# First batch: single slots with five folded by TensorE, w_out's remainders on POOL, and mid_row stored before the wait for um

**Trace summary.** How to read it: one execution, slowest core, us unless ns; L and a number is a source line. 1 busy time by engine, 2 the same in 40 slices (tenths; PEclk the granted TensorE clock), 3 DMA queues, 4 the chain that set the end, 5 groups by cost and what they waited for, 6 DMA issues and landing times.

```text
span 851.5 us, 10120 instructions
## 1 busy us (share of the span) xinstructions
PE 840.2 (99%) x3848; PEld 693.7 (81%) x3848; DVE 437.3 (51%) x659; ACT 431.7 (51%) x477; POOL 540.0 (63%) x304
## 2 busy tenths in 40 slices
PE   7999999999999999999999999999999999999998
PEld 5578878888878788887878888888888888888998
DVE  5574544555445445554535544555544555545553
ACT  2565455454555455445454555544555544554553
POOL 1089977557997646898755555556655566556554
PEclk9999999999999999999999999999999999999999
DMA  8851031224103114202220200150300200100101
GB/s 299 247 173 52 1 108 47 60 87 155 44 15 131 42 53 151 85 25 53 103 60 25 87 1 1 50 169 1 112 1 0 97 1 0 50 1 1 50 0 38
DMA packets 36318, 56.98 MB, mean 67 GB/s; under 512 B 5565, under 2 KB 17997, under 8 KB 36269
## 3 DMA queue, kind: packets, MB, share of 16 engines
q1 hardware_dynamic: 34686, 54.24, 19.9%
q10 hardware_dynamic: 1584, 2.10, 0.7%
HBM read 33.14 MB, written 23.18 MB: 66 GB/s over the span
## 4 chain that ended last, share of the span: by engine, by line
PE 94%; DMA 3%; DVE 1%; issue 1%; ACT 1%; SPq 0%; DVEq 0%
PE acc L543 20%; PE acc L545 20%; PE acc L549 20%; PE ring L510 10%; PE ring L511 10%; PE ring L512 10%; PE ring L505 2%; PE ring L470 2%; DMA xin<-x_dev 1%; DMA a_scr<-a_first 1%; DMA w_mid<-mid_row 0%; PE ring L492 0%; DVE base L793 0%; DMA e_mid<-w_mid 0%; DVE h L798 0%
## 5 line engine op out<-in xcount | busy, mean ns | idle before, releaser
L426 POOL TENSOR_TENSOR g_lo<-g,g_hi 128x1024 fp32r<-128x1024 f32 (+1 forms) x192 | 453.5, 2362 | 289.1 <-ACT g_hi L689 288.0
L687 ACT ACTIVATE g<-h 128x1024 f32<-128x1024 f32 (+1 forms) x192 | 200.2, 1043 | 377.3 <-DVE h L798 375.9
L793 DVE SCALAR_TENSOR_TENSOR base<-u_mid,e_mid,ring 128x512 f32<-128x512 f32 (+1 forms) x192 | 141.3, 736 | 325.4 <-PE ring L512 323.5
L549 PE MATMUL acc<-g_lo,wo_hi 128*128 128x512 f32 (+1 forms) x768 | 296.0, 385 | 0.0
L545 PE MATMUL acc<-g_hi,wo_lo 128*128 128x512 f32 (+1 forms) x768 | 295.9, 385 | 0.0
L543 PE MATMUL acc<-g_hi,wo_hi 128*128 128x512 f32 (+1 forms) x768 | 295.8, 385 | 0.0
L689 ACT ACTIVATE g_hi<-h 128x1024 fp32r<-128x1024 f32 (+1 forms) x192 | 197.0, 1026 | 0.3 <-PE acc L549 0.2
L549 PEld LDWEIGHTS acc<-g_lo,wo_hi 128*128 128x128 f32 x768 | 144.2, 188 | 27.6 <-POOL g_lo L426 0.2
L543 PEld LDWEIGHTS acc<-g_hi,wo_hi 128*128 128x128 f32 x768 | 144.2, 188 | 27.3
L545 PEld LDWEIGHTS acc<-g_hi,wo_lo 128*128 128x128 f32 x768 | 144.2, 188 | 27.2
L797 DVE TENSOR_TENSOR h<-base,ring 128x512 f32<-128x512 f32 (+1 forms) x192 | 129.9, 677 | 6.6
(11 more groups left out here) (57 smaller groups left out, 431.3 us busy)
## 6 DMA issues: line engine op xcount, KB each, us to landing
xin<-x_dev SPq DMA_DIRECT2D x28, 512.0 KB, 6.0
out_t<-out_sb SPq DMA_DIRECT2D x44, 256.0 KB, 2.8
a_in<-a_scr SPq DMA_DIRECT2D x48, 128.0 KB, 2.4
far<-uv SPq DMA_DIRECT2D x16, 240.5 KB, 2.7
uv<-far SPq DMA_DIRECT2D x3, 1024.0 KB, 8.0
a_scr<-a_out SPq DMA_DIRECT2D x6, 480.0 KB
a_scr<-a_out SPq DMA_DIRECT2D x6, 360.0 KB
u_mid<-mid_rows SPq DMA_DIRECT2D x8, 256.0 KB, 4.5
```

The source lines that it names most:

```text
L426: nc.gpsimd.tensor_tensor(g_lo[n % LAG][:, :, w], g[:, r % 2, :, w], g_hi[n % LAG][:, :, w].bitcast(f32), ALU.subtract).then_inc(g_lo_read ...
L549: end = nc.tensor.matmul(acc[:, a, cols], wo_hi[:, f, w], g_lo[n % LAG][:, s, cols], start=False, stop=f == FB - 1)
L687: nc.scalar.activation(g[:, r % 2, :, w], h[:, r % 2, :, w], ACT.Silu)
L793: nc.vector.scalar_tensor_tensor(base[:, r % 2, w], u_mid[j][:, w], e_mid[:, f:f + 1], ring[:, half, 0, w], ALU.mult, ALU.add).then_inc(ba ...
```

**Starting point.**

- time, median of 3: 853.99 us
- time of the profiled execution: 853.63 us
- its span: 851.5 us
- PE busy: 840.2 us, 99%
- DVE, ACT, POOL busy: 437.3, 431.7, 540.0 us
- mean granted TensorE clock: 1.00
- chain that ended last: PE 94%, DMA 3%, DVE 1%, issue 1%, ACT 1%

**Computes.**

```python
def reference(x, w_in, w_out):              # x (4, 3008, 256), w_in (256, 2048), w_out (2048, 256)
    X = np.fft.fft(np.fft.fft(x, axis=1), axis=2).real.astype(np.float32)
    h = X.reshape(12032, 256) @ w_in
    g = h * (1 / (1 + np.exp(-h)))
    return (g @ w_out).astype(np.float32)
```

**Change tried.** The first batch's groups become seven single slots, in place of four single slots, a pair and a single one. Slot 4 is folded on TensorE, from even and odd parts, like slots 0 to 3, with no corners made for it. The end tables (dft47[4:6]) are loaded ahead of slots 4 to 6. POOL makes wo_lo in place of VectorE, four pieces ahead of its first g_lo; ACT issues the load of w_out's second half, after its fourth rounding of e and o, in place of SyncE behind the load of e_mid; ACT rounds the third and fourth pieces of w_out before the first SiLU. SyncE stores mid_row ahead of the second half of the first batch's store and of the wait for um.

```diff
--- before.py
+++ after.py
@@ -64,8 +64,8 @@
 XBUF = 4
 PARTS = [(0, 4), (4, SLOTS)]
 
-FIRST_GROUPS = [(0, 1), (1, 2), (2, 3), (3, 4), (4, 6), (6, 7)]
-FOLDED_BY_PE = 4
+FIRST_GROUPS = [(c, c + 1) for c in range(SLOTS)]
+FOLDED_BY_PE = 5
 
 WEIGHTS = [(odd, q) for odd in (1, 0) for q in range(4)]
 WARM_UP = 2
@@ -105,9 +105,9 @@
 
 
 
-GROUP_SLOT = [0, 1, 2, 3, 4, 6]
-AM_SLOT, UT_SLOT, UM_SLOT, UV_SLOT = 5, 7, 8, 9
-FIRST_SLOT = 11
+GROUP_SLOT = [0, 1, 2, 3, 4, 5, 7]
+AM_SLOT, UT_SLOT, UM_SLOT, UV_SLOT = 6, 8, 9, 10
+FIRST_SLOT = 12
 assert len(JOBS) % 2 == 0 and UNITS % 2 == 0
 
 
@@ -329,11 +329,13 @@
 
             load_x(0, 0)
             sp.dma_start(dft47[:, 0:4, :], dft47_t[:, 0:4, :]).then_inc(dft47_loaded, 16)
-            for c in range(1, SLOTS):
+            for c in range(1, PARTS[0][1]):
+                load_x(0, c)
+            sp.dma_start(dft47[:, 4:6, :], dft47_t[:, 4:6, :]).then_inc(dft47_end_loaded, 16)
+            for c in range(PARTS[0][1], SLOTS):
                 load_x(0, c)
             sp.dma_start(xm[:, :, :, :], x_mid).then_inc(xm_loaded, 16)
             sp.dma_start(mid47[:, :, :, :], mid47_t).then_inc(mid47_loaded, 16)
-            sp.dma_start(dft47[:, 4:6, :], dft47_t[:, 4:6, :]).then_inc(dft47_end_loaded, 16)
             sp.dma_start(fold[:, :, :, :], fold_t).then_inc(fold_loaded, 16)
             load_win(sp, 0)
             sp.dma_start(dft64[:, :, :], dft64_t).then_inc(dft64_loaded, 16)
@@ -343,12 +345,11 @@
             store_a_first(slice(0, FIRST_ROWS), 4, SLOTS)
             load_a(0, 0, stored=32)
             store_um()
+            store_w_mid()
             store_a_first(slice(FIRST_ROWS, ROWS), 0, SLOTS)
             sp.wait_ge(um_stored, 16)
             load_mid(0, 0)
-            store_w_mid()
             load_e_mid()
-            load_wout(sp, 1)
             load_mid(0, 1)
             load_a(0, 1, ring_slot(UV_SLOT + 1), 48)
 
@@ -432,6 +433,12 @@
             nc.gpsimd.tensor_tensor(xm_eo[:, 0], xm[:, 0], xm[:, 1], ALU.add)
             nc.gpsimd.tensor_tensor(xm_eo[:, 1], xm[:, 0], xm[:, 1], ALU.subtract).then_inc(xm_folded, 1)
 
+            for part in range(WO_PARTS):
+                f = slice(part * FB // WO_PARTS, (part + 1) * FB // WO_PARTS)
+                pool.wait_ge(wo_hi_ready, part + 1)
+                nc.gpsimd.tensor_tensor(wo_lo[:, f, :], wout[:, f, :], wo_hi[:, f, :].bitcast(f32),
+                                        ALU.subtract).then_inc(wo_lo_ready, 1)
+
             pool.nop().then_inc(g_lo_ready, SEED)
             pool.nop().then_inc(layer2_done, SEED)
             for r in range(LAG):
@@ -485,8 +492,9 @@
                         dst = ring[0:ROWS, half, kind, s * n:s * n + n]
                         table = dft47_table(kind, s, int(first >= PARTS[1][0]))
                         if i < FOLDED_BY_PE:
-                            nc.tensor.matmul(dst, table, xeo[:, first:end, s, 0], start=True, stop=False)
-                            last = nc.tensor.matmul(dst, dft47[0:ROWS, 2 + s] if kind else table, xeo[:, first:end, s, 1],
+                            at = slice(first % 4, first % 4 + end - first)
+                            nc.tensor.matmul(dst, table, xeo[:, at, s, 0], start=True, stop=False)
+                            last = nc.tensor.matmul(dst, dft47[0:ROWS, 2 + s] if kind else table, xeo[:, at, s, 1],
                                                     start=False, stop=True)
                         else:
                             last = nc.tensor.matmul(dst, table,
@@ -603,12 +611,13 @@
             for _ in range(WARM_UP):
                 nc.tensor.matmul(ring[:, 1, 1, :], base[:, 0, 0:P], base[:, 0, :], start=True, stop=True)
             pe.wait_ge(dft47_loaded, 16)
-            for i in range(FOLDED_BY_PE):
+            for i in range(PARTS[0][1]):
                 dft47_first(i)
             pe.wait_ge(dft47_end_loaded, 16)
             dft47_first(4)
+            dft47_first(5)
             dft47_mid(AM_SLOT)
-            dft47_first(5)
+            dft47_first(6)
             pe.wait_ge(fold_loaded, 16)
             transform_weights(0)
             dft64_mid()
@@ -729,15 +738,17 @@
             for q in range(2, 4):
                 load_win(act, q)
             load_wout(act, 0)
-            copy_a_first(4)
+            for i in range(4, 6):
+                copy_a_first(i)
             copy_mid(am[:, :, :].rearrange("p b k -> p (b k)"), AM_SLOT)
-            copy_a_first(5)
+            copy_a_first(6)
             round_eo(0)
             copy_mid(ut[:, :], UT_SLOT)
             round_eo(1)
             copy_mid(um[:, :], UM_SLOT)
             round_eo(2)
             round_eo(3)
+            load_wout(act, 1)
             round_wo(0)
             round_eo(4)
             for parity in range(2):
@@ -745,12 +756,13 @@
                 round_uv(0, 0, parity, half, fill)
             round_wo(1)
             round_eo(5)
+            round_wo(2)
             for r in range(LAG):
                 half, _, read, _ = ring_slot(FIRST_SLOT + r)
                 if r < 2:
                     round_eo(6 + r)
-                if r > 0:
-                    round_wo(1 + r)
+                if r == 0:
+                    round_wo(3)
                 silu(0, r, half, read)
 
             def batch(b, jobs):
@@ -817,11 +829,6 @@
                     dve.wait_ge(mid_row_ready, q + 1)
                 rest(lo[:, w], acc[:, t % 4, :], hi[:, w]).then_inc(eo_lo_ready, 1)
 
-            def split_wo(part):
-                f = slice(part * FB // WO_PARTS, (part + 1) * FB // WO_PARTS)
-                dve.wait_ge(wo_hi_ready, part + 1)
-                rest(wo_lo[:, f, :], wout[:, f, :], wo_hi[:, f, :]).then_inc(wo_lo_ready, 1)
-
             for i, (first, end) in enumerate(FIRST_GROUPS):
                 for c in range(first, end):
                     if c >= 2:
@@ -838,11 +845,9 @@
                     dve.nop().then_inc(xc_ready, end - first)
             for t in range(4):
                 split_eo(t)
-            split_wo(0)
             split_eo(4)
             for parity in range(2):
                 split_uv(0, 0, parity, (UV_SLOT + parity) % 2, 0)
-            split_wo(1)
             split_eo(5)
 
             dve.nop().then_inc(acc_read_dve, 2)
@@ -856,8 +861,6 @@
                 make_h(0, r, (FIRST_SLOT + r) % 2, FIRST_SLOT + r + 1)
                 if r < 2:
                     split_eo(6 + r)
-                if r > 0:
-                    split_wo(1 + r)
 
             def batch(b, jobs):
                 for kind, arg in jobs:
```

**Effect.** About level: a run takes 0.35% more time than it did.

The changed kernel takes 856.92 us, the median of 8 runs (854.27 to 858.27), beside 854.1 us for the kernel before (852.82 to 855.32, 8 runs): a ratio of 1.0035, with a 95% interval of 1.0026 to 1.0045. It is slower by some 3 us.

A forecast was written before the change was run, and what follows sets the result against it. TensorE was taken to bound the kernel from about 48 us; its matmul at 48.44 us would move to about 46.6 us (VectorE) or 46.8 (POOL), gaining about 1.7 us of 853.99: 852.2 us, range 850.4 to 854.3.

The forecast's parts named there:

- Where the steady run starts: TensorE's prologue: the change wins or loses only by moving the matmul at 48.44 us, to about 46.6 or 46.8 us.
- What the early megabyte meets: DMA before the first base: w_out's second half, about 7 us earlier, adds some 3 us of traffic beside first-batch store and u_mid.
- POOL in place of VectorE: wo_lo: 2.09 us before VectorE's third base goes; POOL makes four pieces at about 2.39 us each before its first g_lo.
- POOL's sum: POOL's path: w_out lands near 36.3 us, one rounding, two pieces and g_lo end at 44.5, 2.3 of matmuls give 46.8.
- The last slot and the store of mid_row: Chain before the first base: last slot copied about 1.2 us earlier, w_mid store at about 29.8 us instead of 32.43.
- The rival named beforehand: w_out's second half lands only at 39 us or store and u_mid slip; POOL's g_lo near 47.3, kernel about 855.2 us.

**Why the prediction was wrong.**

The forecast was 852.2 us, a gain of 1.7 us, with a range of 850.4 to 854.3; the changed kernel took 856.92 us, a loss of 2.8. The main cause of the loss is the new time of one transfer. ACT now sends for the second half of w_out, 1 MB, at 28.27 us, while SyncE is issuing the four reads that bring the first batch's rows back as a_in. TensorE's wait for a_in ended at 31.31 us before and ends at 35.86 us after. This move made alone in the kernel before took 858.73 us against 854.01; the changed kernel without this transfer took 850.55 us. So the transfer's early place costs more than the whole measured loss of 2.8 us, and the other parts give some of it back: the slots and the earlier store of mid_row alone took 852.4 us.

**Where the steady run starts: right as the place to look.** The forecast said that only the start of TensorE's unbroken run could move. It moved from 48.44 to 53.94 us, 5.5 us, and the span of the profiled execution by 4.8 us. From that matmul to the end of the span the kernel before takes 803.1 us and the changed one 802.4 us.

**What the early megabyte meets: the step that failed.** The forecast saw that w_out's second half would go about 7 us earlier into busy DMA engines, and it set some 3 us of traffic (3.5 us by its own 300 GB/s) beside the first batch's store and u_mid, which VectorE's first base needs, so that this base came at 37.6 us and not at 36. It charged nothing to the read-back of a_in, which stands before both and for which TensorE itself waits. That read was taken to be as quick as before. It was not: from the issue of its last piece to the landing it took 6.77 us, and TensorE's idle time before it grew from 0.91 to 5.92 us. Even the 24 KB store of um, issued just behind these, landed after 6.5 us instead of 2.1. The Trainium skill (DMA: Bandwidth & Descriptors, section "Queues, rings and completion order") says that SyncE's and ACT's queues run over the same 16 DMA engines, and that each engine takes turns between the queues that have work; the trace agrees, since the transfer issued on ACT's queue 0.5 us after the first read on SyncE's slowed that read. No run sends for it on SyncE's queue at the same moment, so what the second queue does and what the moment does are not told apart.

**A loss that the sum did not have: the clock.** During the wait the granted clock fell from 1.00 to 0.50 and the 16 transform matmuls took 3.78 us instead of 2.05, 1.73 us more. The same happened where the load alone was moved (3.78 us), and not where the load was left out (2.05 us). The Trainium skill (TensorE: Matmul & The Clock Gate, part 1) says that the gate passes half or all of the clock's pulses, and that activity releases it; the two levels seen here agree. The matmuls behind the transform lost some more. From the start of the transform to the start of the steady run the changed kernel needed 18.08 us, with TensorE idle for 0.15 us of it. With spare matmuls that kept the clock full in front of the transform it was 15.66 us, and with the second half of w_out never loaded 15.91 us. So the clock cost TensorE some 2.2 to 2.4 us there, beside the 4.55 us of the late a_in; what the changed kernel would take with a_in as late and the clock full, no run shows. Its eight executions point the same way: the one with a mean granted clock of 0.999 took 854.27 us, the other seven, at 0.996 to 0.998, took 856.50 to 858.27 us. Whether a_in came sooner in that one is not recorded.

**POOL in place of VectorE: the room was there, the number partly luck.** The forecast put the matmul of 48.44 us at 46.6 us through VectorE's base and h, and at 46.8 us through POOL. With the second half never loaded it began at 46.62 us; POOL's first g_lo ended at 44.17 us against 44.5 forecast, and the kernel took 850.55 us. So POOL has time for the four pieces. But that run leaves out the very transfer with whose landing, at 36.3 us, the forecast began POOL's sum, and its first base came at 37.57 us without the traffic charged to it. Its TensorE was idle for only 0.20 us behind the transform, so the matmul's place there follows mainly from when a_in came (30.71 us). The 46.6 us also does not come out of the forecast's own terms: 37.6 us, plus the old 9.69 us, less the 2.09 us of wo_lo, is 45.2 us. In the changed kernel POOL's second piece starts at 41.30 us, because ACT rounds that piece only after the rows from the late transform.

**The last slot and the store of mid_row: right where they begin, too large in what they gain.** The slot was to be copied 1.2 us earlier than at 21.08 us and mid_row stored 2.6 us earlier. In the changed kernel the copy came at 20.58 us; in the profiles of the five other kernels with the single slots it came at 19.27 to 19.88 us, so 1.2 us was a fair figure. mid_row went out at 30.00 us instead of 32.43. But the store of the last slot's rows still ended at 27.66 us in the changed kernel, against 27.47 us before. With w_out handled as before, these two parts alone took 852.4 us against 854.01; there the store started 1.2 us earlier and took 6.39 us instead of 5.39. The DMA engines were already busy then (a share of 0.99 from 10 to 20 us and 0.84 from 20 to 28 us in the kernel before), and the same store ended anywhere from 25.27 to 27.66 us in the profiles of the kernels with single slots, so one profile of each does not size this gain. e_mid, sooner in the queue, needed 5.34 us in the chain instead of 2.80, and the first base was 0.63 us earlier. In the changed kernel e_mid stood behind SyncE's wait for um and was issued only at 36.41 us.

**The rival named beforehand was partly right.** It had w_out landing late and the kernel at 855.2 us, through POOL. The time was on that side, but w_out's second half landed at 35.7 us, even before the 36.3 us of the forecast: its transfer was harmful by what it delayed. POOL's need for w_out is still real: with the load put back at its old place the read-back came on time, and ACT then waited 6.78 us for w_out and the kernel took 857.06 us. With the load behind the first batch's store it took 855.32 us, with e_mid delayed instead. In neither of these places nor in the changed kernel's does the load recover the time of the kernel before, and a place ahead of the first batch's store was not tried.

**What to carry to other kernels.**

When a transfer is moved earlier, list every transfer that is in flight or issued soon after, on any queue, and ask which of them an engine waits for next; the whole size of the moved one may be charged to the first of these. Where the DMA engines were full here, each new place of the load moved the wait to another transfer (a_in, e_mid or w_out itself) and did not remove it. And if work is moved to another engine because it has time, check when its input lands, and what that landing delays: here POOL had the time, and w_out was not had early in any kernel tried without holding up something else.

**What the runs showed of the hardware.**

A megabyte issued on ACT's queue 0.87 us after the first of four reads on SyncE's queue, the only change in that kernel, made the matmuls that wait for these reads start 4.21 us later (35.52 instead of 31.31 us). That is more than the 3.8 us that 1 MB takes at the 277 GB/s of that stretch, 28 to 36 us (an estimate from the stage's rate).

The clock could also fall just after the idle time had ended. With the load behind the first batch's store TensorE stood for 2.60 us before 43.61 us; the first matmuls behind it still ran at full clock, and the granted clock was 0.50 from 45 to 47 us, with TensorE at work again (stages of that kernel: window, its length, busy time of PE, PEld, DVE, ACT and POOL, granted clock, DMA share, GB/s):

```profile
43.00:45.00 2.00, 1.39 (x5) 1.14 (x6) 1.97 (x4) 1.41 (x2) 2.00 (x2) 0.89 1.03 267
45.00:47.00 2.00, 1.60 (x4) 0.78 (x4) 2.00 (x4) 1.91 (x3) 2.00 (x2) 0.50 0.99 315
```
